# The band mask of an attention, added by VectorE in PSUM instead of by a TensorE matmul

**Trace summary.** How to read it: one execution, slowest core, us unless ns; L and a number is a source line. 1 busy time by engine, 2 the same in 40 slices (tenths; PEclk the granted TensorE clock), 3 DMA queues, 4 the chain that set the end, 5 groups by cost and what they waited for, 6 DMA issues and landing times. The chain is left out here.

```text
span 1103.9 us, 24212 instructions
## 1 busy us (share of the span) xinstructions
PE 1030.4 (93%) x5796; PEld 854.9 (77%) x5797; DVE 504.7 (46%) x1488; ACT 497.8 (45%) x1258; POOL 311.7 (28%) x381
## 2 busy tenths in 40 slices
PE   7999999999759999999999999948999999999995
PEld 5888878888558878877887778737788888888884
DVE  4877787767745443355353663454211132111130
ACT  4777677666525432445352552414322243222341
POOL 3343433333632131133122331131411114111122
PEclk8999999978879999999999999969999999999998
DMA  6334343435138141153232551016511114111110
GB/s 229 117 138 155 126 164 125 145 136 183 58 130 333 45 181 34 37 183 144 87 129 87 185 184 39 29 45 251 176 48 42 45 57 175 44 46 40 39 40 1
DMA packets 45124, 122.89 MB, mean 111 GB/s; under 512 B 6060, under 2 KB 6940, under 8 KB 42016
## 3 DMA queue, kind: packets, MB, share of 16 engines
q1 hardware_dynamic: 36064, 99.44, 25.7%
q0 software_dynamic: 8880, 22.43, 5.6%
q10 hardware_dynamic: 144, 0.60, 0.2%
HBM read 98.86 MB, written 25.46 MB: 113 GB/s over the span
## 5 line engine op out<-in xcount | busy, mean ns | idle before, releaser
L866 PE MATMUL y_ps<-slots,hThi 128*128 x440 | 182.2, 414 | 5.7 <-DVE hTlo L1072 5.1
L866 PE MATMUL h_ps<-slots,xhi 128*128 (+1 forms) x440 | 181.3, 412 | 5.2 <-DVE xlo L1016 4.8
L868 PE MATMUL y_ps<-slots,hTlo 128*128 x440 | 175.7, 399 | 0.0
L867 PE MATMUL y_ps<-slots,hThi 128*128 x440 | 175.3, 398 | 0.0
L867 PE MATMUL h_ps<-slots,xhi 128*128 (+1 forms) x440 | 173.8, 395 | 0.0
L868 PE MATMUL h_ps<-slots,xlo 128*128 (+1 forms) x440 | 173.4, 394 | 0.0
L1016 DVE TENSOR_TENSOR xlo<-x_ps,xhi 128x512 fp32r<-128x512 f32 x57 | 39.4, 691 | 258.2 <-ACT xhi L970 256.8
L1072 DVE TENSOR_TENSOR hTlo<-hT_ps,hThi 128x512 fp32r<-128x512 f32 x110 | 70.8, 685 | 181.7 <-ACT hThi L995 181.7
L964 ACT ACTIVATE hid<-h_ps 128x512 f32<-128x512 f32 x110 | 65.8, 598 | 192.2 <-PE h_ps L868 192.2
L990 ACT ACTIVATE yrow<-y_ps,paybuf 128x512 f32<-128x512 f32 x55 | 37.8, 688 | 231.6 <-PE y_ps L868 231.6
L610 POOL TENSOR_TENSOR k_lo<-raw,k_hi 128x264 fp32r<-128x264 f32 x96 | 74.0, 771 | 126.5 <-ACT k_hi L416 125.3
(11 more groups left out here) (173 smaller groups left out, 1775.5 us busy)
## 6 DMA issues: line engine op xcount, KB each, us to landing
staging<-in_w SPq DMA_DIRECT2D x48, 1024.0 KB, 5.3
raw<-in_qk SPq DMA_DIRECT2D x24, 1040.0 KB, 4.8
xin<-bucket SPq DMA_DIRECT2D x57, 256.0 KB, 2.6
values<-in_v SPq DMA_DIRECT2D x24, 256.0 KB, 4.9
bucket<-zeros POOLq DMA_DIRECT2D x10, 264.0 KB, 2.3
bucket<-zeros SPq DMA_DIRECT2D x6, 264.0 KB, 2.2
paybuf<-bucket POOLq DMA_DIRECT2D x55, 8.0 KB, 2.1
consts<-in_consts ACTq DMA_DIRECT2D x1, 584.0 KB, 6.5
```

The source lines that it names most:

```text
L866: pe.matmul(out, lhs_hi[:, c, :], hi, start=(start and k == 0), stop=False, skip_group_check=True)
L867: pe.matmul(out, lhs_hi[:, c, :], lo, start=False, stop=False, skip_group_check=True)
L868: mm = pe.matmul(out, lhs_lo[:, c, :], hi, start=False, stop=(stop and k == len(chunks) - 1), skip_group_check=True)
```

**Timings so far.**

| what | value |
|---|---|
| time, median of 3 runs | 1098.15 us (1097.71 to 1098.93) |
| span of the profiled execution | 1103.9 us |
| TensorE matmuls busy | 1030.4 us (93%) |
| VectorE busy | 504.7 us (46%) |
| ScalarE busy | 497.8 us (45%) |
| GpSimd busy | 311.7 us (28%) |

**Task.**

```python
def _attn_ref(q, k, v, n_sink, window):          # q, k, v: 4 batches, 8 heads, 768 rows, 64
    scores = (1.0 / np.sqrt(D)) * np.matmul(q, k.transpose(0, 1, 3, 2))
    keep = is_sink | in_window                   # key < 4, or 0 <= row - key < 128
    scores = np.where(keep, scores, -1000000000.0)
    scores = scores - np.max(scores, axis=-1, keepdims=True)
    a = np.exp(scores)
    a = a / (np.sum(a, axis=-1, keepdims=True) + 1e-09)
    return np.matmul(a, v).astype(np.float32)
...
x = _moe_ref(attn_out as 3072 rows of 512)       # 8 experts, 512 -> 1024 -> 512
return _moe2_ref(x)                              # the same with a bias by modality
```

**Patch.** The mask matmul of each head is gone, with the bfloat16 copies of the mask and the identity that it read. VectorE instead runs one `tensor_tensor_reduce` for each head, in place of one `tensor_reduce` for the pair: it adds the float32 mask to the scores, multiplies by the negated scale, writes the result back to PSUM, and gives the minimum of each row, which is the negated maximum. The exponential reads with scale -1. The scale is no longer put into q, so the mask's value is divided by it. TensorE waits for the first constants' load directly.

```diff
-    put("masks", np.where(keep, 0.0, NEG))
+    put("masks", np.where(keep, 0.0, NEG / SCALE))
...
-    masks = sb("masks", [P, 4, KEYS], BF16)
-    identb = sb("identb", [P, P], BF16)
+    masks = cst("masks").rearrange("p (a n) -> p a n", a=4)
...
-                pe.matmul(out, identb[:, :], masks[:, i if i < 2 else 2 + i % 2, lo:], start=True, stop=False,
-                          skip_group_check=True)
-                pe.matmul(out, q_parts[:, g % 2, h, :], hi, start=False, stop=False,
+                pe.matmul(out, q_parts[:, g % 2, h, :], hi, start=True, stop=False,
                           skip_group_check=True)
                 mm = pe.matmul(out, q_parts[:, g % 2, h, :], lower, start=False, stop=True,
                                skip_group_check=True)
...
-                pe.wait_ge(setup, 2)
+                pe.wait_ge(setup, 1)
...
-        pe.wait_ge(setup, 1)
+        pe.wait_ge(dram["const_loaded"][0], 16)
...
-            nc.scalar.activation(q_hi, q, ACT.Copy, scale=SCALE).then_inc(q_rounded, 1)
+            nc.scalar.copy(q_hi, q).then_inc(q_rounded, 1)
...
                 e = nc.scalar.activation(probs[:, g % 2, h, lo:], s_ps[s % 2][:, hh, lo:KEYS], ACT.Exp,
-                                         bias=nmax[:, s % 2, hh:hh + 1],
+                                         bias=nmax[:, s % 2, hh:hh + 1], scale=-1.0,
                                          accum_out=sums[:, g % 2, h:h + 1])
...
-            nc.vector.scalar_tensor_tensor(out=q_hi[lower], in0=q[lower], scalar=SCALE, in1=q_hi[lower].bitcast(F32),
-                                           op0=ALU.mult, op1=ALU.subtract).then_inc(q_split, 1)
+            nc.vector.tensor_tensor(q_hi[lower], q[lower], q_hi[lower].bitcast(F32), ALU.subtract)\
+              .then_inc(q_split, 1)
...
-            nc.vector.tensor_reduce(nmax[:, s % 2, :], s_ps[s % 2][:, :, lo:KEYS], AX.X, ALU.max, negate=True)\
-              .then_inc(max_ready, 1)
+            dve.sem_inc(dve_steps, 1)
+            for hh in range(2):
+                scored = s_ps[s % 2][:, hh, lo:KEYS]
+                last = nc.vector.tensor_tensor_reduce(scored, scored, masks[:, i if i < 2 else 2 + i % 2, lo:], -SCALE,
+                                                      LARGE, ALU.add, ALU.min, nmax[:, s % 2, hh:hh + 1])
+            last.then_inc(max_ready, 1)
...
-        nc.vector.tensor_copy(identb[:, :], ident)
-        nc.vector.tensor_copy(masks[:, :, :].rearrange("p a n -> p (a n)"), cst("masks")).then_inc(setup, 1)
```

More of the change, by code:

```diff
@@ L48 @@
 SCALE = DH ** -0.5
+LARGE = 3.0e38
 TMAX = 32
@@ L474, in _ @@
         walk(act, step)
+    dve_steps = sem("dve_steps")
     @block.vector
```

**Outcome.** The kernel now needs 2.3% more time.

| | before | after |
|---|---|---|
| time, median | 1098.54 us (4 runs, 1097.71 to 1099.80) | 1124.55 us (4 runs, 1118.19 to 1130.95) |
| span of the profiled execution | 1103.9 us | 1122.7 us |
| TensorE matmuls busy, whole span | 1030.4 us | 1042.2 us |
| VectorE busy, whole span | 504.7 us | 531.0 us |
| start of the last row tile's position (end of the attention) | 307.6 us | 328.7 us |

The change makes the kernel slower: the ratio is 1.0228, with a 95% interval of 1.0197 to 1.0258, so it is clearly above 1, and whether it is above 1.02 is open. The attention ends 21.1 us later in the profiled execution, and the span is 18.8 us longer, so all of the loss arose in the attention. (The medians lie 26.0 us apart; the profiled execution of the kernel before, with its span of 1103.9 us, was a long one.) TensorE issues 192 matmuls fewer and is busy for longer.

A forecast was written before the change was run, and what follows sets the result against it. The prediction took TensorE to bound the attention, with VectorE the near limit after the change. Of 20.6 us removed about 8 us stay, plus 1 us at the start, giving 1089 us, range 1077 to 1107 us.

The forecast's parts named there:

- TensorE sets the pace: Attention: TensorE, busy 38.95 of 40 us, is the limit, so removing its mask matmuls takes 20.6 us off the path.
- VectorE pays 0.3 us more a step: Mask and maximum on VectorE in the attention: 1.0 us a step against 0.70, 29 us over 96 steps.
- VectorE's busy time becomes the near limit: Attention: VectorE's busy time goes from 213 to 242 us, against 257 us for TensorE alone; late copies make TensorE wait.
- About 8 us stay: Attention: net gain left after somewhat more than half of TensorE's 20.6 us is given back through VectorE.
- Plus 1 us at the start: Ahead of the first scores: the 1.25 us cast of the masks goes, a further gain of 1 us.
- The other side: Attention: accumulator reads don't overlap, VectorE pays 0.55 us more a step, attention takes 286 us, time about 1106 us; slower 0.30.

**Why the prediction was wrong.**

The forecast was a gain of 9 us, to 1089 us; the kernel became 26.0 us slower.

**Main cause.** VectorE's copy of the turned probabilities, for which TensorE waits, stands behind the changed instruction and behind the low part of q in VectorE's queue. The changed instruction takes 0.18 to 0.25 us longer in each step, and in the step where a block ends the low part of q then mostly runs beside GpSimd's subtraction and takes 0.81 us where it takes 0.42 alone. The copy comes late: between 60 and 280 us the weights of TensorE's value product waited 15.2 us for it, where it was 7.5, and TensorE was granted a lower clock, 0.85 instead of 0.93. What shows it: in the changed kernel, with VectorE's copy moved ahead of its low part of q and nothing else altered, the time fell from 1124.55 to 1102.90 us, and the waits to 3.9 us, while the same exchange in the kernel before gave 1097.86 us beside 1096.98. How the 21.7 us divide between the longer instruction, GpSimd's subtraction and the clock is not shown.

**The step that failed: TensorE sets the pace, so taking its 20.6 us of mask matmuls away is a gain to start from, of which VectorE gives some 12 us back.** The size of one matmul, 0.117 us, was read rightly from the distance of starts. The path was read from a busy share, 38.95 of 40 us. With the mask matmul left out and VectorE as before, a block at full clock went from 11.09 to 10.96 us, 0.13 of 0.94 us, since its longest step, the one in which a block ends, stayed at 3.48 us. In that kernel the clock fell too, from 0.93 to 0.88, and the attention's last position came 3.4 us earlier, not 20.6, in the one execution there is; even the 3.4 us are less than executions of one kernel differ by. With the copy in time, the changed kernel took 1.0046 times as long as the kernel before without the matmul and 1.0023 times with it.

**VectorE pays 0.3 us more a step: right in kind, too large.** The pair of instructions with their accumulator reads took 0.88 us in half of the wide steps and 0.95 in the other half, against 0.70. The two reads mostly overlap.

**VectorE's busy time becomes the near limit, its copies come later and TensorE waits for them: the mechanism occurred, the reckoning by busy time failed.** VectorE was busy 173.45 of 220 us in the changed kernel, far from full. The cost came through order: scores, maximum, low part of q, copy, value product is one chain that spans the engines. It was already as long as TensorE's work beside it: with TensorE's mask matmul left out and nothing else changed, the wait for the copy in that longest step of a full block went from 0.17 to 0.34 us and the step stayed as long. VectorE's longer part alone, with the mask matmul put back as ballast in the changed kernel, cost 10.9 us (1107.92 us beside 1096.98); both together cost 26.0 us.

**About 8 us stay: the sum left the clock out.** It treated TensorE's speed as fixed, and the mean clock between 60 and 280 us fell from 0.93 to 0.85. By the blocks' rows some 3 to 6 of the 7.15 us that six blocks lost go with the lower clock, which is an estimate. But the mean clock alone doesn't account for the times: with the same ballast put in front of the transposes the clock rose to 0.91, yet the copy was still late and that execution took 1119.36 us, while with the copy first the clock was 0.91 too and the execution took 1099.72 us.

**Plus 1 us at the start: didn't occur.** VectorE's 1.25 us cast went, but the first position was written at 44.6 us instead of 42.5; between 20 and 60 us the clock was 0.68, where it was 0.96 before.

**The other side, 1106 us from VectorE's busy time,** was named with the right engine and the wrong quantity, and so lay 18 us short; the range ended at 1107 us.

**What to carry to other kernels.**

An engine that is busy 97% in a loop of several engines is not yet the bound: before counting work taken from it as gain, follow the distance between its starts through one period, and find what each wait would be once that work is gone. Work moved from a busy engine to an idle one lands in some place of its queue; look at what stands behind it there, put what others wait for ahead of what has steps of lead, and see which instruction of a neighbouring engine it now falls beside. Treat TensorE's clock as a result of the schedule: less work for it and more waits can cost more than they save.

**What the runs showed of the hardware.**

- TensorE's clock went with its work in both directions. Without the mask matmuls, and with VectorE as before, the mean clock between 60 and 280 us was 0.88 instead of 0.93. A useless matmul of 260 bfloat16 columns for each head lifted it in the changed kernel from 0.85 to 0.90 in front of the scores and to 0.91 in front of the transposes.
- In the kernels in which the copy came in time, the deep dips of the clock (0.50 to 0.73 in a block) stood in the block that follows the short one of 10.2 us, at the change of batches, where there was one at all. In the changed kernel three blocks in a row had 0.73 to 0.79. With the mask matmul gone alone, a whole block of 15.09 us ran at 0.50; before, the block in that place took 10.56 us in one batch and 13.50 us at a clock of 0.72 in another.
- The in-place add, scale and minimum over 260 float32 in PSUM takes 442 ns a record, and two of them with their reads 0.88 or 0.95 us, against 0.70 us for one maximum over 520.
- VectorE's low part of q, which reads two operands in SBUF, took 0.42 us alone. Beside GpSimd's subtraction, also from SBUF, the order of starts decided between 60 and 280 us: where VectorE's began 0.03 to 0.34 us earlier, it took 0.42 us in all 30 cases of the two kernels, and the subtraction up to 1.00 us instead of 0.74; where the subtraction had begun 0.02 to 0.05 us earlier, VectorE's took 0.97 to 1.00 us, and with 0.21 to 0.23 us 0.81 or 0.82 us. An 8 element comparison that picks the expert averaged 231 ns before and 528 ns after: alone it took 0.23 us, and 0.69 to 0.80 us where the subtraction began within 0.04 us of it or up to 0.08 us before.
